# Slot experts: hidden rows of four experts in one bank, turned together

### Which function is being tuned?

```python
def moe2(x, phi, w1, w2):      # x 3072x384, phi 384x32, w1 8x384x1024, w2 8x1024x384
    logits = x @ phi
    d = np.exp(logits - logits.max(0)); d /= d.sum(0) + 1e-9
    slot_input = (d.T @ x).reshape(8, 4, 384)
    for e in range(8):
        h = np.maximum(slot_input[e] @ w1[e], 0.0)
        slot_out[e] = h @ w2[e]
    c = np.exp(logits - logits.max(1)); c /= c.sum(1) + 1e-9
    return c @ slot_out.reshape(32, 384)
```

### What does the change do?

First products of experts 0 to 3 add onto one bank, those of 4 to 7 onto another; each bank has one relu, one turn of two transposes and one copy. The copy spreads the columns into hTz, which GpSimd has filled with zeros, so that a window of 32 columns is again one expert's four slots between zeros. The order becomes first products 0 to 4, turn 0, the turn of the combining weights, first products 5 to 7, second product 0, turn 1, second products 1 to 7. The weights' buffers are laid out anew, and the v1 come ahead of the v2.

```diff
-    v1_at = [r_raw, r_x, r_x + SET, r_x + 2 * SET, r_w + W1_PART, r_w + 2 * W1_PART + W2_PART, r_x2 + W1_PART, r_raw]
-    v2_at = [r_raw + W1_PART, r_x + W1_PART, r_x + SET + W1_PART, r_w, r_w + 2 * W1_PART, r_x2, r_x2 + 2 * W1_PART,
-             r_raw + W1_PART]
+    v1_at = [r_raw, r_raw + W1_PART, r_x, r_x + W1_PART, r_x + SET, r_x + SET + W1_PART, r_x + 2 * SET, r_w]
+    v2_at = [r_w + W1_PART, r_w + 2 * W1_PART, r_w + 2 * W1_PART + W2_PART, r_x2, r_x2 + W1_PART, r_x2 + 2 * W1_PART,
+             r_raw, r_raw + W1_PART]
...
+    hTz = at("hTz", [P, F // P, E2 * (SLOTS + PER)], F32, r_x + (HALVES - 1) * X_HALF)
...
-        mixture = [("first", 0), ("first", 1)]
-        for x in range(0, E2, 2):
-            mixture += [("turn", x), ("turn", x + 1)]
-            for w in (x, x + 1):
-                if w + 2 < E2:
-                    mixture.append(("first", w + 2))
-                mixture.append(("second", w))
+        GROUP = 4
+        mixture = [("first", x) for x in range(GROUP + 1)] + [("turn", 0), ("weights", 0)]
+        mixture += [("first", x) for x in range(GROUP + 1, E2)] + [("second", 0), ("turn", 1)]
+        mixture += [("second", x) for x in range(1, E2)]
...
             g.memset(slotT[:], 0.0).then_inc(slotT_clear, 1)
+            g.memset(hTz[:], 0.0).then_inc(hTz_clear, 1)
...
             sp.wait_ge(pe_c, PE_X2_PART)
+            load_v2(3)
+            sp.wait_ge(pe_c, PE_EARLY)
+            load_v2(4)
+            sp.wait_ge(pe_c, PE_LATE)
             load_v2(5)
-            sp.wait_ge(pe_c, PE_EARLY)
-            load_v1(6)
-            sp.wait_ge(pe_c, PE_LATE)
+            sp.wait_ge(pe_c, PE_AT["first", 0])
             load_v2(6)
-            sp.wait_ge(pe_c, PE_AT["first", 0])
-            load_v1(7)
-            sp.wait_ge(pe_c, PE_AT["second", 0])
+            sp.wait_ge(pe_c, PE_AT["first", 1])
             load_v2(7)
...
-            for x in range(E2):
-                act.wait_ge(pe_c, PE_AT["first", x])
-                if x == 0:
+            for g in range(E2 // GROUP):
+                act.wait_ge(pe_c, PE_AT["first", GROUP * g + GROUP - 1])
+                if g == 0:
                     act.wait_ge(dve_c, D_COLINV)
-                a.activation(hs[x % 2][:], ph[x % 2][:, 0:QF], ACT.Relu, scale=col_inv[:, 0:1]).then_inc(act_c, 1)
+                a.activation(hs[g][:], ph[g][:, 0:QF], ACT.Relu, scale=col_inv[:, 0:1]).then_inc(act_c, 1)
...
-            for x in range(E2):
-                dve.wait_ge(pe_c, PE_AT["turn", x])
-                n = step(d.tensor_copy(hT[x % 2][:], turn_bank[x % 2][:, 0:QF].rearrange("p (j n) -> p j n", n=P)))
+            dve.wait_ge(hTz_clear, 1)
+            for g in range(E2 // GROUP):
+                own = slice(GROUP * g, GROUP * (g + 1))
+                dve.wait_ge(pe_c, PE_AT["turn", g])
+                n = step(d.tensor_copy(hTz[:].rearrange("p m (e s) -> p m e s", e=E2)[:, :, own, 0:PER],
+                                       turn_bank[g][:, 0:QF].rearrange("p (m e s) -> p m e s", e=E2, s=PER)[:, :, own, :]))
...
-                        mm = t.matmul(ph[x % 2][32 * j:32 * j + 32, 0:QF], slotT[:, kk, x * SLOTS:(x + 1) * SLOTS],
-                                      v1_sb[x][:, kk, j * QF:(j + 1) * QF], start=(kk == 0), stop=(kk == KT - 1))
+                        mm = t.matmul(ph[x // GROUP][32 * j:32 * j + 32, 0:QF], slotT[:, kk, x * SLOTS:(x + 1) * SLOTS],
+                                      v1_sb[x][:, kk, j * QF:(j + 1) * QF], start=(x % GROUP == 0 and kk == 0),
+                                      stop=(x % GROUP == GROUP - 1 and kk == KT - 1))
...
-                        mm = t.matmul(po[1][32 * j:32 * j + 32, 0:DM], hT[x % 2][:, i, 32 * j:32 * j + 32],
+                        mm = t.matmul(po[1][32 * j:32 * j + 32, 0:DM], hTz[:, 4 * i + j, x * SLOTS:(x + 1) * SLOTS],
                                       v2_sb[x][:, QF // P * j + i, :], start=(x == 0 and i == 0),
```

More of the change, by code:

```diff
@@ L309, in build @@
     free[0] = r_h
-    hT = [small(f"hT{i}", [P, QF // P, P]) for i in range(2)]
     hs = [small(f"hs{i}", [P, QF]) for i in range(2)]
@@ L315, in build @@
     fold_r = small("fold_r", [P, 4 * SLOTS], F32R)
+    DIRECT = 4
+    c_rep = small("c_rep", [P, DIRECT, 4, SLOTS])
     assert free[0] <= r_free
-    DIRECT = 4
-    free[0] = r_x + (HALVES - 1) * X_HALF
-    c_rep = small("c_rep", [P, DIRECT, 4, SLOTS])
+    hTz = at("hTz", [P, F // P, E2 * (SLOTS + PER)], F32, r_x + (HALVES - 1) * X_HALF)
+    assert F // P * E2 * (SLOTS + PER) * 4 <= X_HALF
+    free[0] = v1_at[E2 - 1]
     cR_hi = small("cR_hi", [P, DIRECT, P], F32R)
@@ L325, in build @@
     so_lo = small("so_lo", [P, DM], F32R)
-    assert free[0] <= r_x + HALVES * X_HALF
+    assert free[0] <= v1_at[E2 - 1] + W1_PART
     free[0] = r_stage
@@ L420, in build @@
         slotT_clear = sem("slotT_clear")
+        hTz_clear = sem("hTz_clear")
         act_out, dve_out = sem("act_out"), sem("dve_out")
@@ L567, in build @@
         PE_COMBINE = [10, 12]
-        mixture = [("first", 0), ("first", 1)]
-        for x in range(0, E2, 2):
-            mixture += [("turn", x), ("turn", x + 1)]
-            for w in (x, x + 1):
-                if w + 2 < E2:
-                    mixture.append(("first", w + 2))
-                mixture.append(("second", w))
+        GROUP = 4
+        mixture = [("first", x) for x in range(GROUP + 1)] + [("turn", 0), ("weights", 0)]
+        mixture += [("first", x) for x in range(GROUP + 1, E2)] + [("second", 0), ("turn", 1)]
+        mixture += [("second", x) for x in range(1, E2)]
         PE_AT = {name: PE_COMBINE[1] + 1 + i for i, name in enumerate(mixture)}
-        PE_REP = PE_AT["turn", E2 - 1] + 1
-        for name in [("second", E2 - 2), ("second", E2 - 1)]:
-            PE_AT[name] += 1
         PE_PICK = PE_AT["second", E2 - 1] + 1
@@ L589, in build @@
         A_EXPS, A_LOGITS, A_SHRINK, A_EARLY, A_CLATE, A_COMBINE = 1, 2, 5, 6, 7, 9
-        A_FIRST = [A_COMBINE + 1 + x for x in range(E2)]
-        A_REP = A_COMBINE + E2 + 1
+        A_HIDDEN = [A_COMBINE + 1, A_COMBINE + 2]
+        A_REP = A_COMBINE + 3
         A_SO, A_S = A_REP + 1, A_REP + 2
@@ L596, in build @@
         D_ROWINV = D_COMBINE + 3
-        D_TURN = [D_ROWINV + 1 + x for x in range(E2)]
-        D_TURN = [x + 2 for x in D_TURN]
+        D_TURN = [D_ROWINV + 3, D_ROWINV + 4]
         D_CREP = D_ROWINV + 1
@@ L894, in _ @@
             load_v1(0)
-            load_v2(0)
+            load_v1(1)
             assert SET + W1_PART <= 2 * 2 * X_PART and 2 * SET <= 3 * 2 * X_PART
             sp.wait_ge(h_filled, step_of(E - 1, 1, 1, FT - 1) + 1)
-            load_v1(1)
-            load_v2(1)
             load_v1(2)
+            load_v1(3)
+            load_v1(4)
             sp.wait_ge(h_filled, step_of(E - 1, 2, 1, FT - 1) + 1)
-            load_v2(2)
+            load_v1(5)
             sp.wait_ge(h_filled, step_of(E - 1, B - 1, 0, FT - 1) + 1)
-            load_v1(3)
+            load_v1(6)
             def rows_of_v2(e, f0, f1):
@@ L915, in _ @@
                 sp.wait_ge(h_filled, step_of(E - 1, B - 1, 1, f1 - 1) + 1)
-                rows_of_v2(3, f0, f1)
-                part_of_v1(4, kk)
+                part_of_v1(7, kk)
+                rows_of_v2(0, f0, f1)
                 sp.wait_ge(o_step, step_of(E - 1, B - 1, 1, f1 - 1) + 1)
-                rows_of_v2(4, f0, f1)
-                part_of_v1(5, kk)
+                rows_of_v2(1, f0, f1)
+                rows_of_v2(2, f0, f1)
             sp.wait_ge(pe_c, PE_X2_PART)
+            load_v2(3)
+            sp.wait_ge(pe_c, PE_EARLY)
+            load_v2(4)
+            sp.wait_ge(pe_c, PE_LATE)
             load_v2(5)
-            sp.wait_ge(pe_c, PE_EARLY)
-            load_v1(6)
-            sp.wait_ge(pe_c, PE_LATE)
+            sp.wait_ge(pe_c, PE_AT["first", 0])
             load_v2(6)
-            sp.wait_ge(pe_c, PE_AT["first", 0])
-            load_v1(7)
-            sp.wait_ge(pe_c, PE_AT["second", 0])
+            sp.wait_ge(pe_c, PE_AT["first", 1])
             load_v2(7)
@@ L1153, in _ @@
                 a.activation(cT_hi[:, c0:c1], combine_bank[n][:, 0:c1 - c0], ACT.Copy).then_inc(act_c, 1)
-            for x in range(E2):
-                act.wait_ge(pe_c, PE_AT["first", x])
-                if x == 0:
+            for g in range(E2 // GROUP):
+                act.wait_ge(pe_c, PE_AT["first", GROUP * g + GROUP - 1])
+                if g == 0:
                     act.wait_ge(dve_c, D_COLINV)
-                a.activation(hs[x % 2][:], ph[x % 2][:, 0:QF], ACT.Relu, scale=col_inv[:, 0:1]).then_inc(act_c, 1)
-            act.wait_ge(pe_c, PE_REP)
+                a.activation(hs[g][:], ph[g][:, 0:QF], ACT.Relu, scale=col_inv[:, 0:1]).then_inc(act_c, 1)
+            act.wait_ge(pe_c, PE_AT["weights", 0])
             a.activation(cR_hi[:].rearrange("p i n -> p (i n)"), po[2][:, 0:DIRECT * P], ACT.Copy).then_inc(act_c, 1)
@@ L1540, in _ @@
             step(d.tensor_copy(fold_r[:], fold[:]))
```

(32 more changed lines are left out.)

### Where does the old version spend its time?

The page is one execution under the profiler, slowest core; times in us unless marked ns, Lnnn a source line. Parts: engine busy times, 40 slices in busy tenths (PEclk is TensorE's granted clock), DMA queues, the critical chain, the costliest instruction groups (busy, mean ns, idle before and its releaser), DMA issues.

```text
span 1012.8 us, 18124 instructions
## 1 busy us (share of the span) xinstructions
PE 995.0 (98%) x7082; PEld 945.3 (93%) x7082; DVE 359.0 (35%) x782; ACT 288.3 (28%) x613; POOL 123.1 (12%) x146
## 2 busy tenths in 40 slices
PE   8999999999999999999999999999999999999995
PEld 6889999999999999999999999999999999999943
DVE  6555646555543222222222222222222222222433
ACT  5543433343423311111123111111231222222323
POOL 3541221122100500000014000000230000000000
PEclk9999999999999999999999999999999999999998
DMA  9753332533303120000002000000030004011695
GB/s 189 189 99 66 79 73 60 99 65 60 78 13 137 49 77 1 0 0 0 1 1 92 32 0 0 0 0 0 0 125 1 2 1 182 5 62 63 217 345 187
DMA packets 131186, 67.05 MB, mean 66 GB/s; under 512 B 106928, under 2 KB 126896, under 8 KB 131120
## 3 DMA queue, kind: packets, MB, share of 16 engines
q1 hardware_dynamic: 126480, 63.87, 22.8%
q10 hardware_dynamic: 4640, 2.31, 0.8%
HBM read 56.72 MB, written 4.72 MB: 61 GB/s over the span
## 4 chain that ended last, share of the span: by engine, by line
PE 93%; SPq 2%; DVE 2%; DMA 1%; ACT 1%; issue 0%; DVEq 0%; ACTq 0%
PE ph L1719 14%; PE po L1738 13%; PE po L1740 13%; PE po L1739 13%; PE ph L1721 13%; PE ph L1720 13%; PE pair L1667 2%; PE pc L1695 2%; PE pc L1701 1%; PE pair L1677 1%; PE ph L1959 1%; PE po L1974 1%; PE pair L1649 1%; PE pair L1653 1%; PE pair L1804 1%; DMA raw<-in_moe_w_dram 1%
## 5 line engine op out<-in xcount | busy, mean ns | idle before, releaser
L1318 DVE SCALAR_TENSOR_TENSOR h_lo<-ph,h_hi 128x384 fp32r<-128x384 f32 x256 | 142.6, 557 | 501.3 <-ACT h_hi L1030 500.1
L1030 ACT ACTIVATE h_hi<-ph 128x384 fp32r<-128x384 f32 x256 | 125.9, 492 | 507.7 <-PE ph L1721 507.7
L1719 PE MATMUL ph<-xT,w_hi 128*128 128x384 f32 (+1 forms) x768 | 263.5, 343 | 0.7 <-DVE xT L1299 0.7
L1738 PE MATMUL po<-w_hi,h_hi 128*128 128x384 f32 x768 | 259.9, 338 | 0.1
L1721 PE MATMUL ph<-xT,w_lo 128*128 128x384 f32 (+1 forms) x768 | 257.1, 335 | 0.0
L1740 PE MATMUL po<-w_hi,h_lo 128*128 128x384 f32 x768 | 257.0, 335 | 0.0
L1720 PE MATMUL ph<-xT,w_hi 128*128 128x384 f32 (+1 forms) x768 | 257.0, 335 | 0.0
L1739 PE MATMUL po<-w_lo,h_hi 128*128 128x384 f32 x768 | 256.8, 334 | 0.0
L1719 PEld LDWEIGHTS ph<-xT,w_hi 128*128 128x128 f32 x768 | 144.2, 188 | 6.3 <-issue 4.8
L1738 PEld LDWEIGHTS po<-w_hi,h_hi 128*128 128x128 f32 x768 | 144.2, 188 | 2.3 <-issue 1.5
L1720 PEld LDWEIGHTS ph<-xT,w_hi 128*128 128x128 f32 x768 | 144.4, 188 | 0.0
(11 more groups left out here) (304 smaller groups left out, 752.0 us busy)
## 6 DMA issues: line engine op xcount, KB each, us to landing
v<-in_moe_w_dram SPq DMA_DIRECT2D x12, 1536.0 KB, 8.9
raw<-in_moe_w_dram SPq DMA_DIRECT2D x6, 1536.0 KB, 8.6
q_in<-in_q_dram SPq DMA_DIRECT2D x48, 96.0 KB, 2.7
v_in<-in_v_dram SPq DMA_DIRECT2D x48, 96.0 KB, 2.6
k_in<-in_k_dram SPq DMA_DIRECT2D x47, 96.0 KB, 2.6
f_in<-in_f_logit_dram SPq DMA_DIRECT2D x43, 96.0 KB, 2.6
x_raw<-yT SPq DMA_DIRECT2D x46, 72.0 KB, 2.2
v<-in_moe_w_dram SPq DMA_DIRECT2D x6, 512.0 KB, 4.9
```

The source lines that it names most:

```text
L1030: a.activation(h_hi[:, f % 2, :], ph[f % 2][:, 0:BLK], ACT.Relu).then_inc(h_hi_done, 1)
L1318: d.scalar_tensor_tensor(out=h_lo[:, f % 2, :], in0=ph[f % 2][:, 0:BLK], scalar=0.0, in1=h_hi[:, f % 2, :].bitcast(F32), op0=ALU.max, op1= ...
L1719: t.matmul(bank, wh, xh, start=(kk == 0), stop=False, skip_group_check=True)
L1738: t.matmul(bank, hh, w2_hi[:, f, :], start=(f == 0), stop=False, skip_group_check=True)
```

### How fast was the old version?

| | us |
|---|---|
| median of 3 (lowest, highest) | 1015.09 (1014.7, 1015.38) |
| profiled execution, its own time | 1015.18 |
| its span in the profile | 1012.8 |
| PE busy | 995.0 (98%) |
| DVE busy | 359.0 (35%) |
| ACT busy | 288.3 (28%) |
| chain of waits: first matmul of the first products | 970.66 |
| chain of waits: end of the second products | 995.35 |

### What did the forecast say?

TensorE was taken to set the time from 970.66 to 995.35 us, 24.7 us of nearly all matmuls; products and turns in the new order summed to 22.2 us, 2.5 less, giving 1012.6 us, range 1011.9 to 1013.7 us.

### Did it help?

The kernel needs nearly the same time, 0.18% less.

In 17 executions of each kernel, taken side by side, the changed kernel took 1012.94 us (1012.36 to 1014.25) and the kernel before 1014.51 us (1013.9 to 1015.55). The ratio is 0.9982 with a 95% interval of 0.9976 to 0.9989: 1.8 us faster by the ratio, 1.1 to 2.4 by its interval. The later comparison of the same two programs gave 0.9982 again (0.9973 to 0.9991).

A forecast was written before the change was run, and what follows sets the result against it.

The forecast's parts named there:

- the twelve transposes: TensorE's turns of the hidden values: twelve of sixteen transposes go, with six relus and six copies.
- the wait for the first relu: Before the first turn: about 0.5 us with nothing left to multiply goes, since a fifth first product covers the relu.
- the prediction's list of what goes: In the TensorE stage: twelve of sixteen hidden-value transposes, six relus, six copies and the first wait of about 0.5 us.
- The loads: Weight loads should not bind: same bytes in the same gaps, last one issued near 973.3 us, wanted near 991 us.
- The fill: GpSimd's zero fill of 2304 columns, 2.2 us; if it slows the small vector operations, up to 1 us comes back, 1013.6 us.
- The outcome on the slower side: Fill shuts VectorE out for 2.2 us and last second weights land over 1 us late: about 1015.8 us; slower by over 0.2%, 0.05.
- The chance of 0.75: Whole kernel: faster by over 0.2% had 0.75, within 0.2% had 0.20, slower by over 0.2% had 0.05.
- all of it is on the path: The TensorE stage's whole saving, 2.5 us, was claimed to be on the path.
- simply start when it ends: Behind the TensorE stage: weighting tiles and output stores were said to start when its 24.7 us chain of matmuls ends.

### Why was the prediction right?

**The stage.** The prediction took the 24.7 us of products and turns ahead of the output tiles as bound by TensorE, and summed the new order to 22.2 us. It measured 22.36 us in both profiles, 2.33 us less than the 24.69 us before, and this shorter stretch of matmuls is the main cause of the faster kernel: 1012.94 against 1014.51 us. Product by product the sum was right to 0.03 us: five first products 6.66 us (forecast 6.69), three more 4.02 (4.01), a second product 1.29, the last seven 9.21 (9.2). Only the two turns were too short in the sum, 0.37 us each where 0.30 was put.

**Of what the gain is made.** Two parts were named, the twelve transposes and the wait for the first relu. With twelve transposes put back and nothing else, the stage grew by 1.30 us. The wait was 0.55 us before (973.48 to 974.03). The remaining 0.48 us lies, by the two chains, in the products (21.49 us before, 21.18 after: 0.31) and in the turns (2.21 us before, 0.74 after: 1.47, which is 0.17 more than the twelve transposes cost when put back). The old order passed from products to a turn and back four times, the new one twice, and the first product behind a turn took 1.43 us against 1.29; the prediction's list of what goes leaves this out, though its sum, built from such rows, holds it. This part was not tried alone. That the cover matters was shown: with four first products ahead of the first turn and the second turn ahead of all second products, the stage took 23.69 us, 1.33 us longer.

**The loads.** They were said not to bind, and did not. Even with the last load of 1.5 MB held back by ten microseconds the second products took 9.25 us instead of 9.21.

**The fill.** Up to 1 us was set aside for the zero fill on GpSimd disturbing VectorE. It took 2.02 us, where 2.2 was forecast, and cost nothing that could be measured: with three fills in a row the chain from VectorE's reduction to the first matmul was 6.40 us, as it is with one and with none. The outcome on the slower side needed this and late weights together; neither came.

**The size.** 1012.6 us was forecast, 2.5 us below the 1015.09 us of the first times; measured were 1.8 us by the ratio, 1.1 to 2.4 by its interval, and 1.8 (0.9 to 2.7) in the repetition. That the forecast came within 0.3 us of 1012.94 us is partly luck: the three first times of the kernel before had a median 0.6 us above that of the 17 (1014.51 us), and 2.5 us below the latter would have been 1012.0. The chance of 0.75 went to a gain of over 0.2%, and 0.18% was measured. The step that was too simple is "all of it is on the path": the output stores behind the tiles "simply start when it ends". They do start 2.3 us sooner, but they have a length of their own. A packet of 16 KB of program takes 0.96 us of one of the 16 DMA engines among the stores, and one engine ends about 1 us after the others: 16.1 us from the first store's issue to the end in the changed kernel, 15.0 us in the profiled executions of the kernel before. With 128 instructions more on TensorE's side the packet came ahead of the stores, which then took 15.0 us; 6 more on ScalarE or 5 on VectorE left it and the 16.1 us where they were. With TensorE's program longer by 96 instructions at its very start, where it waits for data anyway, the packet came ahead of the stores, these took 15.35 us, and the kernel ran at 0.9966 (0.9954 to 0.9978) of the kernel before, which does not stand clear of the changed kernel's 0.9982 (0.9976 to 0.9989).

The full 1.1 us is not what the change lost, since the kernel before pays it too in about half of its executions, if the difference between its own times and spans is read rightly. In five groups of them, the executions of that kind are longer in own time by 0.1 to 1.2 us. A change that makes it the rule, where it was 58 of 107, then costs by this estimate between 0.46 x 0.1 and 0.46 x 1.2, at most 0.6 us, and 2.33 less that lies within the interval; so does 2.33 itself (1.1 to 2.4), and the times alone don't show a loss at the stores. Scatter adds to it: copies of one program begin the first products up to 0.9 us apart, and programs that differ from the changed one in nothing that costs time (three fills; a few met waits on ScalarE or on VectorE) came out at 0.9975 (0.9966 to 0.9984).

**What stays open.** What decides on which side of the stores the packet falls is not settled. Two kernels with a longer TensorE program ahead of the stores had it ahead of them too, in one profile each. But with twelve transposes back, and again with every engine's program as long as in the kernel before, the packet stayed among the stores. The kernel before seems to show it on both sides from one execution to the next, so there the moment may be a close race; that is a guess.

### What carries over to other kernels?

Where small products alternate with relu and transpose, sum the products of several experts in one bank through operands with zeros around them, and give each relu a product to hide behind: here the order was worth as much as the fewer transposes. After a gain ahead of the output, read the last microseconds by DMA share as well: a share of one sixteenth at the end is one late DMA engine, and one packet of program can be the reason. Waits that pad TensorE's program to move the packet cost more than it does (13.0 us for 256 of them here); extra instructions where the engine waits for its first data cost nothing in the stretch.

### What was not expected of the hardware?

- One 16 KB packet of instructions, 0.96 us on one of 16 DMA engines that are otherwise filled with stores, came with stores that took 1.1 us longer (16.1 against 15.0 us). At the end one engine's worth of stores was left over (a DMA share of 0.07), and the idle engines did not take it over.
- 256 waits that are already met, 128 instructions, held TensorE for 13.0 us, about 0.10 us an instruction. Twenty-four such instructions, in a place where TensorE had just been waiting, came with a fall of the granted clock to 0.51 and nearly 3 us more for the five products behind them.
- A transpose of 128 x 128 in a run of eight took 0.108 us each beyond the first two (0.37 us for two, 1.02 us for eight); in the old order a turn of four, with its transitions, took 0.59 us.
- A fill of 2304 columns on GpSimd beside a chain of small VectorE operations, even three times over, did not lengthen one of them measurably.
